# Linear attention, a gated layer and routed experts: the turn of y put between the turns of x, v stored by pairs of heads, and two reorderings around the gathered rows

## The edit

- `v` comes from the host as `[B, S, 4 pairs, 64, 2]`, the two heads of a pair interleaved; `v_sb` becomes `[P, JS, 4, 65, 2]`. A load moves pieces of 128 values (512 bytes); the short unit comes by one DMA from an array of its own. The moving operand of `kv_sum` then has every second value of a row.
- In the gated layer the order on TensorE becomes: `output` t = 0; x quarters 0 and 1 (banks 6 and 7); a third of `output` t = 1; `turn_y` (bank 6); a third; x quarters 2 and 3 (banks 7 and 6); a third; `gates`. VectorE's and ScalarE's lists follow.
- In GpSimd's loop `gather_ahead(t)` stands first; the wait for the scatter of the tile before stands behind it and ahead of the copies and the lookup, in place of the wait at the end of the tile. The reading of the number of tiles is behind `gather_ahead(0)`.
- SyncE waits for `xg_in` to be 48, that is for the gathered rows of tile 2, ahead of `load_expert(1)`.

```diff
-        v_sb = sb("v_sb", [P, JS, H, V1], F32, a_ctx)
+        v_sb = sb("v_sb", [P, JS, NPAIR, V1, 2], F32, a_ctx)
+        x_bank = (6, 7, 7, 6)
...
-                    sp.dma_start(v_sb[:, j, :, 0:D], v[b, tokens(j)]).then_inc(v_in[j], 16)
+                    sp.dma_start(v_sb[:, j, :, 0:D, :], v[b, tokens(j)]).then_inc(v_in[j], 16)
                     return
-                for a in range(2):
-                    sp.dma_start(v_sb[a * TAIL:(a + 1) * TAIL, JF, 0:NPAIR, 0:D],
-                                 v[b, tokens(JF)].rearrange("s (h a) d -> s a h d", a=2)[:, a]).then_inc(v_in[JF], 16)
+                sp.dma_start(v_sb[:, JF, 0:NPAIR // 2, 0:D, :], v_tail[b]).then_inc(v_in[JF], 16)
...
             used = sp.value_load(table[0:1, T_USED:T_USED + 1], min_val=1, max_val=E)
+            sp.wait_ge(xg_in, 48)
             with sp.If(used > 1):
...
-            tiles = pool.value_load(table[0:1, T_TILES:T_TILES + 1], min_val=1, max_val=SLOTS)
             def tile(t):
+                gather_ahead(t)
+                pool.wait_ge(o_out, alone(pool, t * 16))
                 col = pool.value_load(table[0:1, bass.ds(t + T_COL, 1)], min_val=0, max_val=PLACES - 1)
                 pool.tensor_copy(row_out[:], place_rows[:, bass.ds(col, 1)]).then_inc(ro_ready, 1)
                 pool.tensor_copy(scale_row[:], scale_at[:, bass.ds(col, 1)]).then_inc(sr_ready, 1)
                 pool.wait_ge(ro_ready, alone(pool, t))
                 pool.wait_ge(sr_ready, alone(pool, t))
                 scale_lookup(scale_rows, NT, scale_row[:, 0:1])
-                gather_ahead(t)
                 scatter(t, row_out[:, 0:1])
-                pool.wait_ge(o_out, alone(pool, t * 16 + 16))
             gather_ahead(0)
-            pool.wait_ge(o_out, 16)
+            tiles = pool.value_load(table[0:1, T_TILES:T_TILES + 1], min_val=1, max_val=SLOTS)
...
-                                mm = pe.matmul(sums(a, i)[cols, :], feat[:, s, sign, at:at + TAIL], v_sb[:, j, 2 * h + a, :],
+                                mm = pe.matmul(sums(a, i)[cols, :], feat[:, s, sign, at:at + TAIL], v_sb[:, j, h, :, a],
...
-                output(g, 1, 0, FC // 2)
+                output(g, 1, 0, FC // 3)
+                turn_y(g, i_y, 0)
+                output(g, 1, FC // 3, 2 * FC // 3)
                 if not last:
-                    turn_x(i0 + 2, 2)
-                    turn_x(i0 + 3, 3)
-                    i0 = i0 + 4
-                turn_y(g, i0, 0)
-                output(g, 1, FC // 2, FC)
-                gates(g, i0, 0)
+                    for c in range(2, KC):
+                        turn_x(i0 + (c + 1), c, x_bank[c])
+                output(g, 1, 2 * FC // 3, FC)
+                gates(g, i_y, 0)
```

More of the change, by code:

```diff
@@ L26, with build @@
 P = 128
-def build(nc, qT, kT, v, w_phi, w_gate, w_val, w_out, w_router, w_outgate, w12, out):
+def build(nc, qT, kT, v, v_tail, w_phi, w_gate, w_val, w_out, w_router, w_outgate, w12, out):
     B, NPAIR, _, S = qT.shape
@@ L404, in _ @@
             pool.memset(ident[:], 0.0).then_inc(consts, 1)
-            pool.memset(v_sb[:, :, :, D:V1], 1.0).then_inc(consts, 1)
+            pool.memset(v_sb[:, :, :, D:V1, :], 1.0).then_inc(consts, 1)
             for i, (s, n) in enumerate(((tr_free, 2), (prod_ready, 2), (hi_ready, 2), (lo_ready, 2), (y_copied, 2), (lg_done, 1),
@@ L526, in _ @@
             pool.wait_ge(xg_in, alone(pool, tiles * 16 + 32))
+            pool.wait_ge(o_out, alone(pool, tiles * 16))
         @block.scalar
@@ L560, in _, with x_high @@
                 features(U, bank2[1][:], by_half(U))
-            def x_high(i0, c):
+            def x_high(i0, c, at):
                 act.wait_ge(tr_done, i0)
-                act.activation(x_hi[:, c, :], bank[6 + c % 2][:, 0:GT], ACT.Copy).then_inc(xhi_ready, 1)
+                act.activation(x_hi[:, c, :], bank[at][:, 0:GT], ACT.Copy).then_inc(xhi_ready, 1)
             def hidden(g):
@@ L585, in _ @@
             for c in range(KC):
-                x_high(c + 1, c)
+                x_high(c + 1, c, 6 + c % 2)
             with act.Fori(0, NG - 1) as g:
@@ L590, in _ @@
                 for c in range(KC):
-                    x_high(g * 6 + (4 + c + 1), c)
+                    x_high(g * 6 + (4 + c + 1 + c // 2), c, x_bank[c])
                 y_copy(g, 1)
@@ L733, in _, with x_low @@
                     differences(U)
-            def x_low(i, c):
+            def x_low(i, c, at):
                 dve.wait_ge(xhi_ready, i)
-                dve.tensor_tensor(x_lo[:, c, :], bank[6 + c % 2][:, 0:GT], x_hi[:, c, :], ALU.subtract
+                dve.tensor_tensor(x_lo[:, c, :], bank[at][:, 0:GT], x_hi[:, c, :], ALU.subtract
                                   ).then_inc(tr_free, 1)
@@ L871, in _ @@
             for c in range(2):
-                x_low(c + 1, c)
+                x_low(c + 1, c, 6 + c % 2)
             normalise(2 * KUNITS - 2)
             for c in range(2, KC):
-                x_low(c + 1, c)
+                x_low(c + 1, c, 6 + c % 2)
             normalise(2 * KUNITS - 1)
@@ L881, in group @@
                     for c in range(KC):
-                        x_low(g * KC + (KC + c + 1), c)
-                    y_turned(g, g * 6 + 8, 0)
+                        if c == 2:
+                            y_turned(g, g * 6 + 6, 0)
+                        x_low(g * KC + (KC + c + 1), c, x_bank[c])
             group(0, True, False)
@@ L1071, in kv_sum @@
                 pe.wait_ge(exp_done, U + 1)
-                pe.wait_ge(v_in[j], 16 * (b + 1) * (1 if j < JF else 2))
+                pe.wait_ge(v_in[j], 16 * (b + 1))
                 def sums(a, i):
@@ L1098, in kv_sum @@
                                 mm = pe.matmul(sums(a, i)[cols, :], feat[rows, s, sign, h * F + half * TAIL:h * F + (half + 1) * TAIL],
-                                               v_sb[rows, JF, h, :], start=False, stop=True, skip_group_check=True)
+                                               v_sb[rows, JF, h // 2, :, h % 2], start=False, stop=True, skip_group_check=True)
                 mm.then_inc(mm_done, 1)
@@ L1155, in _, with turn_x @@
             turn(2 * KUNITS - 1)
-            def turn_x(i, c):
+            def turn_x(i, c, at):
                 pe.wait_ge(tr_free, i + 1)
                 for t in range(TT):
-                    mm = pe.transpose(bank[6 + c % 2][:, t * P:(t + 1) * P], x_in[:, t, c * P:(c + 1) * P], ident[:])
+                    mm = pe.transpose(bank[at][:, t * P:(t + 1) * P], x_in[:, t, c * P:(c + 1) * P], ident[:])
                 mm.then_inc(tr_done, 1)
@@ L1247, in group @@
                 i0 = g * 6 + 4
+                i_y = i0
                 if not last:
                     pe.wait_ge(xin_in, g * 16 + 32)
-                    turn_x(i0, 0)
-                    turn_x(i0 + 1, 1)
+                    for c in range(2):
+                        turn_x(i0 + c, c, x_bank[c])
+                    i_y = i0 + 2
                 else:
                     turn_rows(0)
-                output(g, 1, 0, FC // 2)
+                output(g, 1, 0, FC // 3)
+                turn_y(g, i_y, 0)
+                output(g, 1, FC // 3, 2 * FC // 3)
                 if not last:
-                    turn_x(i0 + 2, 2)
-                    turn_x(i0 + 3, 3)
-                    i0 = i0 + 4
-                turn_y(g, i0, 0)
-                output(g, 1, FC // 2, FC)
-                gates(g, i0, 0)
+                    for c in range(2, KC):
+                        turn_x(i0 + (c + 1), c, x_bank[c])
+                output(g, 1, 2 * FC // 3, FC)
+                gates(g, i_y, 0)
             n_gv = 4 * KC
@@ L1266, in _ @@
             for c in range(2):
-                turn_x(c, c)
+                turn_x(c, c, 6 + c % 2)
             attend(2 * KUNITS - 2)
             for c in range(2, KC):
-                turn_x(c, c)
+                turn_x(c, c, 6 + c % 2)
             attend(2 * KUNITS - 1)
@@ L1360, in _ @@
                 layer2(t, rank, 1, EC)
-_NAMES = ["qT", "kT", "v", "w_phi", "w_gate", "w_val", "w_out", "w_router", "w_outgate", "w12"]
+_NAMES = ["qT", "kT", "v", "v_tail", "w_phi", "w_gate", "w_val", "w_out", "w_router", "w_outgate", "w12"]
 def kernel(q, k, v, w_phi, moe_x=None, moe_w_gate=None, moe_w_val=None, moe_w_out=None, moe2_x=None,
@@ L1375 @@
     c = np.ascontiguousarray
+    full = S // P * P
     def pairs(x):
@@ L1386 @@
     arrays = {
-        "qT": pairs(q), "kT": pairs(k), "v": c(v.transpose(0, 2, 1, 3)), "w_phi": c(w_phi),
+        "qT": pairs(q), "kT": pairs(k), "v": c(v[:, :, :full].reshape(B, H // 2, 2, full, D).transpose(0, 3, 1, 4, 2)),
+        "v_tail": c(v[:, :, full:].reshape(B, H // 4, 2, 2, S - full, D).transpose(0, 3, 4, 1, 5, 2)
+                    ).reshape(B, P, H // 4, D, 2), "w_phi": c(w_phi),
         "w_gate": c(moe_w_gate), "w_val": c(moe_w_val),
```

## What the kernel has to compute

```
phi(x): proj = x @ w_phi (64 x 128); proj -= max(abs(proj)); [exp(proj), exp(-proj)]
kv  = sum over s of phi(k)^T v        z = sum over s of phi(k)
x   = phi(q) kv / (phi(q) z + 1e-6)                                  # attention, per head
y   = (silu(x @ w_gate) * (x @ w_val)) @ w_out                       # 512 -> 1536 -> 512
e   = argmax(y @ router); p = softmax(y @ router)[e]; s = sigmoid(y @ outgate)[e]
out = p * s * (relu(y @ w1[e]) @ w2[e])                              # 8 experts, 512 -> 1024 -> 512
```

## Baseline

| what | us |
|---|---|
| median of 3 runs (lowest, highest) | 923.47 (920.25, 925.78) |
| the profiled execution | 925.89 |
| its span | 924.2 |
| TensorE busy | 883.9 (96%) |
| VectorE, ScalarE, GpSimd busy | 371.1, 266.0, 163.0 |
| TensorE's share of the chain that ended last | 87% |

### One profiled run, no edit

The page is one execution under the profiler, slowest core; times in us unless marked ns, Lnnn a source line. Parts: engine busy times, 40 slices in busy tenths (PEclk is TensorE's granted clock), DMA queues, the critical chain, the costliest instruction groups (busy, mean ns, idle before and its releaser), DMA issues.

```text
span 924.2 us, 21562 instructions
## 1 busy us (share of the span) xinstructions
PE 883.9 (96%) x8176; PEld 794.7 (86%) x8177; DVE 371.1 (40%) x827; ACT 266.0 (29%) x488; POOL 163.0 (18%) x222
## 2 busy tenths in 40 slices
PE   9898999999999999999999999999978999999994
PEld 6787899989999898998989999898857888788883
DVE  5676895313223142232313223145754323624531
ACT  4564453222122121212222222125232222413311
POOL 5774302500000000000000000000123232432321
PEclk9999999999999999999999999999989999999997
DMA  9985734200000100101001000005161114215110
GB/s 244 256 226 151 237 118 128 74 24 23 13 34 0 45 0 11 34 0 45 0 11 34 11 34 0 23 1 194 35 217 47 45 45 156 105 39 209 40 35 18
DMA packets 62178, 68.50 MB, mean 74 GB/s; under 512 B 30382, under 2 KB 46894, under 8 KB 62128
## 3 DMA queue, kind: packets, MB, share of 16 engines
q1 hardware_dynamic: 55280, 45.20, 16.1%
q0 software_dynamic: 6560, 22.56, 7.8%
q10 hardware_dynamic: 288, 0.02, 0.0%
HBM read 54.11 MB, written 14.70 MB: 74 GB/s over the span
## 4 chain that ended last, share of the span: by engine, by line
PE 87%; DMA 5%; issue 3%; DVE 2%; SPq 1%; ACT 1%; POOL 1%; POOLq 0%; DVEq 0%; ACTq 0%
PE bank L1172 34%; PE bank L1193 15%; PE bank L1311 10%; PE bank L1283 9%; PE bank L1064 4%; PE bank L1141 4%; PE bank L1088 4%; PE bank L1209 2%; PE bank L1298 2%; DMA out<-o_sb,row_out 1%; DMA e_w<-w 1%; PE bank L1124 1%; PE bank L1202 1%; PE bank L1236 1%; DMA xg<-y_rows,early_rows 1%
## 5 line engine op out<-in xcount | busy, mean ns | idle before, releaser
L848 DVE TENSOR_TENSOR prod<-silu,bank 128x256 f32<-128x256 f32 x108 | 45.5, 422 | 248.5 <-ACT silu L575 248.1
L1172 PE MATMUL bank<-x_hi,wg_hi 128*128 128x256 f32 x432 | 125.2, 290 | 0.0
L1172 PE MATMUL bank<-x_hi,wv_hi 128*128 128x256 f32 x432 | 122.3, 283 | 0.0
L1172 PE MATMUL bank<-x_lo,wv_hi 128*128 128x256 f32 x432 | 122.3, 283 | 0.0
L1172 PE MATMUL bank<-x_hi,wv_lo 128*128 128x256 f32 x432 | 122.2, 283 | 0.0
L1172 PE MATMUL bank<-x_hi,wg_lo 128*128 128x256 f32 x432 | 122.2, 283 | 0.0
L1172 PE MATMUL bank<-x_lo,wg_hi 128*128 128x256 f32 x432 | 122.1, 283 | 0.0
L575 ACT ACTIVATE silu<-bank 128x256 f32<-128x256 f32 x108 | 41.4, 383 | 253.1 <-PE bank L1172 253.1
L1193 PE MATMUL bank<-wo_hi,h_hi 128*128 128x512 f32 x216 | 86.0, 398 | 0.0
L1193 PE MATMUL bank<-wo_hi,h_lo 128*128 128x512 f32 x216 | 84.5, 391 | 0.0
L1193 PE MATMUL bank<-wo_lo,h_hi 128*128 128x512 f32 x216 | 84.1, 390 | 0.0
(11 more groups left out here) (199 smaller groups left out, 1603.9 us busy)
## 6 DMA issues: line engine op xcount, KB each, us to landing
e_w<-w SPq DMA_DIRECT2D x32, 512.0 KB, 5.6
stage<-w_out POOLq DMA_DIRECT2D x16, 384.0 KB, 3.9
x_in<-x_rows SPq DMA_DIRECT2D x9, 512.0 KB, 3.6
y_rows<-y_sb SPq DMA_DIRECT2D x18, 256.0 KB, 2.0
k_sb<-kT SPq DMA_DIRECT2D x16, 256.0 KB, 5.5
v_sb<-v SPq DMA_DIRECT2D x16, 256.0 KB, 5.5
q_sb<-qT SPq DMA_DIRECT2D x16, 256.0 KB, 3.5
x_rows<-x_sb SPq DMA_DIRECT2D x16, 256.0 KB, 3.6
```

Source lines behind the costliest of these rows:

```text
L848: dve.tensor_tensor(prod[:, c % 2, :], silu[:, c % 2, :], bank[2 + c % 2][:, 0:GT], ALU.mult).then_inc(prod_ready, 1)
L1172: mm = pe.matmul(acc[:, 0:GT], w[:, k, cols], x[:, k, :], start=(k == 0 and i == 0), stop=(k == KC - 1 and i == 2))
```

## Forecast, written ahead of the run

TensorE, busy 883.9 of 924.2 us, was taken as the bound, so only its stops and the tail count. Terms -7.4 - 4.5 + 0.9 + 2.0 - 2.5 = -11.5 us, from 923.47 to 912.0; own range 907 to 917, stated range 904.5 to 919.

## Measured

Run time went down by 1.1%.

The changed kernel took 913.66 us (median of 4 runs, 912.95 to 917.03) against 924.62 us (4 runs, 920.25 to 929.38): a ratio of 0.9889, 95% interval 0.9857 to 0.9921. The profiled execution has a span of 912.5 us. The forecast was 912.0, from 904.5 to 919.

A forecast was written before the change was run, and what follows sets the result against it.

The forecast's parts named there:

- Part 1: Gated layer: `turn_y` between the x turns loses its wait and runs faster in eight groups, 7.4 us gained.
- Part 2: GpSimd's loop: gather first ends late rows at tile 3 and third expert, 4.5 us gained; last lookup costs 0.9.
- Still inside ten: GpSimd's gather: even the 8.2 us it can take beside a weight load fits the ten us available.
- Part 3: Second expert's load held: TensorE's stop moves to tile 2's turn of h, half clock behind it; 2.0 us lost.
- Part 4: Units of k and v: 512-byte packets cut DMA share to about 0.83 and nameless stops by 2.5 us; pitch free.
- the first rival: Held second expert's load gains 6.7 us: chunks land before ScalarE needs them, TensorE never stops; 903.5 us, chance 0.10.

The follow-up runs named there:

- experiments 6: Changed kernel with the splitting of the second expert's weights begun one tile later (tile 2, not tile 1): ratio to before 0.9853.
- experiment 10: Changed kernel with the second expert's split a tile later, scale lookup ahead of the gather, and each head's v side by side: ratio to before 0.9839.
- 11: Changed kernel with the second expert's split a tile later and the scale lookup ahead of the gather: 907.20 us, ratio to before 0.9823.
- experiment 8: Changed kernel with pairs of heads still loaded in 512-byte pieces, but each head's 65 numbers of v side by side: ratio to before 0.9873.
- experiment 3: Kernel before with GpSimd's new order alone (gather first, reading of the number of tiles behind the first gather): ratio to before 0.9925.
- experiment 5: Changed kernel without SyncE's wait for tile 2's gathered rows ahead of the second expert's load: ratio to before 0.9854.
- experiment 4: Kernel before with only SyncE's wait for tile 2's gathered rows ahead of the second expert's load: ratio to before 1.0029.
- experiments 1: Kernel before with only the new order of the turns in the gated layer (`turn_y` between the x turns): ratio to before 0.9911.
- 2: Kernel before with only v loaded by interleaved pairs of heads: ratio to before 0.9962.
- 12: Changed kernel with the second expert's split a tile later and lookup first, without the wait ahead of that expert's load: 910.83 us, ratio 0.9862.

## Review

### Why the prediction was right

The sum was -11.5 us; the ratio says -10.3, interval -7.3 to -13.2.

- **Part 1, -7.4.** Right in place and size: B is 7.3 us shorter, in the changed kernel and alone.
- **Part 2, -4.5 + 0.9.** Right in the mechanism: the stops at tile 3 and at the third expert are gone, and every `scaled` in a quiet stretch waits for the lookup, though 0.4 to 0.5 us and not 0.9. (The turn of rows ends at 719.38 + 0.44 = 719.82, not 719.98, so 0.7 was the sum.) What I left out is the first gather's earlier start, which without the hold shortens the 5.3 us stop to 2.1. "Still inside ten" for a gather beside a load held only because TensorE stood still for the turn of h: in experiments 6, 10 and 11, without that stop, the rows of tile 3 come 1.2 to 1.8 us late.
- **Part 3, +2.0.** Right: the stop moved from the turn of rows to the turn of h (6.0 us for "some 7"), ScalarE waited for chunks, and the half clock came behind it; against the kernel before 1.65 - 0.2 = 1.4 us lost. The last chunk's split began 9.5 us after the first issue, as the row of the third expert had it. Against the same kernel without the hold it is more, 3.6 us, since the early gather had already taken most of what the hold was to save.
- **Part 4, -2.5.** The DMA share came out at 0.85 for my 0.83, but the term was mis-sized: A is 1.0 us shorter in the profiled pair, and 149.7 in the mean of the seven kernels with interleaved pairs against 149.9 in the four with the old packets (149.2 and 149.5 without the stretches at half clock). Two things: the pitch, which I had put at nothing, costs 16 x 0.09 and 4 x 0.07, 1.7 us; and the nameless stops lose 1.6 us, not 2.5 (means 5.0 and 3.4). The packets themselves were read nearly right: on SyncE's queue, between 20 and 60 us, those of 256 bytes took 18 ns and those of 512 bytes 27 (medians, before and changed), a cut of 25% for the same bytes, between the prediction's 29% and 14%. The Trainium skill's "SBUF — State Buffer", under Door 1, would have an 8-byte pitch in fp32 free; experiment 8 measured 0.09 us on 2.02, so the measurement decides, small as it is.

Two numbers of the prediction are slips that change nothing: the first rival's time is 923.47 - 20.2 = 903.3, not 903.5, and its chances by its own words give faster 0.85 and same 0.08.

The parts don't simply add up. Parts 2 and 3 together were forecast at -4.5 + 0.9 + 2.0 = -1.6 us. Alone, part 2 is about -4.9 (C of experiment 3 against the mean, 259.6, of the three kernels with the old order and no hold). The hold costs 3.6 beside it (experiment 5) and 1.3 alone (experiment 4 against the same mean). Together, C is 257.8, 1.8 us under that mean and 2.7 under the profiled execution of before. With -7.3 for part 1 and nothing for v the traces make it -9.1 to -10.0 us. So the mechanism of parts 1 to 3 was right, and that the number is as near as it is, with the 2.5 us of part 4 not there, is in part luck: the interval is 3 us either way. The ratios of experiments 1 to 4 add up to 15.9 us, more than the whole change; each has an interval of 2 to 3 us either way, and the hold costs more beside the early gather than alone.

### What to carry to other kernels

When a wait is put in to keep a transfer out of the way of another, look at who stands in line for the held one: here the engine that split the held weights had the next tile's relu behind it, and the stop only changed its place. Moving that work one tile later made the room, and uncovered a third wait, a small lookup in the same traffic. An indirect gather that left half a microsecond earlier relative to a big load had its rows there two to three microseconds earlier, so register reads ahead of it count. And look at the granted clock before comparing two executions: a stop in one of them can be followed by a stretch at half clock that has nothing to do with the change.

### What the runs showed of the hardware

- Behind TensorE's stop of 6.0 us the half clock cost 1.65 us more. Behind shorter stops it came or did not, and their length alone doesn't tell: among the experts the granted clock fell to 0.50 for some 3 us behind stops of 1.8 (experiment 10), 2.1 (3), 2.4 (1) and 2.6 us (5) and stayed at 1.00 behind 1.7 (11), 2.1 (6), 2.5 (12) and 2.5 us (before, at 706.88); in the units of k and v it fell behind a stop of 2.4 us in experiment 3 and stayed at 1.00 behind one of 2.4 us at the same place in the kernel before.
- fp32 matmuls whose moving operand has a pitch of 8 bytes took 4.5% longer than contiguous ones of 65 columns (2.11 and 2.02 us for 32 of them).
- A gather of 128 rows of 2 KB takes 3.4 us alone. Beside a load of 4 MB it took 5.5 to 6.1 us where it was issued 0.05 to 0.2 us behind the load's first chunk, and 7.3 to 8.4 us where it was issued 0.7 us behind.
- TensorE's 56 stops without a releaser in the units of k and v, 0.2 to 2.4 us each, all end 1.2 to 1.7 us after a packet of 16,384 bytes of the "instruction" queue has landed.
- On SyncE's queue packets of 256 bytes took 18 ns and packets of 512 bytes 27 ns (medians, before and changed).
